# Linear attention with interleaved real and imaginary rows and a shuffle in place of a rotation matmul

**Profile.** The page is one execution under the profiler, slowest core; times in us unless marked ns, Lnnn a source line. Parts: engine busy times, 40 slices in busy tenths (PEclk is TensorE's granted clock), DMA queues, the critical chain, the costliest instruction groups (busy, mean ns, idle before and its releaser), DMA issues.

```text
span 808.9 us, 13053 instructions
## 1 busy us (share of the span) xinstructions
PE 688.4 (85%) x5160; PEld 515.6 (64%) x5160; DVE 613.9 (76%) x1234; ACT 396.5 (49%) x723; POOL 0.2 (0%) x4
## 2 busy tenths in 40 slices
PE   0025737999999988999999898999999999999998
PEld 0024636876656676876656677876657788776575
DVE  4999996899888756799988766799888765541463
ACT  6503055533757644533757653533766424333465
POOL 0000000000000000000000000000000000000000
PEclk9999577999999987999999998999999999999999
DMA  8384452410028461410018561410026540000001
GB/s 326 163 233 118 119 143 55 156 40 0 1 72 226 135 177 41 156 40 1 0 59 228 150 173 41 158 39 1 0 79 184 152 112 10 0 1 1 0 22 40
DMA packets 95837, 73.84 MB, mean 91 GB/s; under 512 B 10912, under 2 KB 87968, under 8 KB 95136
## 3 DMA queue, kind: packets, MB, share of 16 engines
q1 hardware_dynamic: 95776, 73.01, 30.0%
HBM read 49.34 MB, written 23.65 MB: 90 GB/s over the span
## 4 chain that ended last, share of the span: by engine, by line
PE 46%; DVE 33%; DMA 10%; ACT 5%; issue 3%; SPq 3%; DVEq 0%; ACTq 0%
PE wide L1371 6%; DVE cv L1010 5%; PE wide L1342 5%; PE wide L1390 4%; PE wide L1267 4%; PE wide L1332 4%; DVE m L839 3%; DMA out_dram<-h 3%; PE wide L1425 3%; PE wide L1366 3%; DMA heads_dram<-araw 3%; PE bank L1441 2%; PE wide L1279 2%; DMA heads<-heads_dram 2%; DVE heads L1014 2%
## 5 line engine op out<-in xcount | busy, mean ns | idle before, releaser
L1332 PE MATMUL wide<-x_hi_lo,win_hi 128*128 128x384 f32 x384 | 109.0, 353 | 1.5 <-DVE x_hi_lo L972 1.5
L1342 PE MATMUL wide<-heads,wout 128*128 128x384 f32 x256 | 89.6, 493 | 5.8 <-DVE heads L1014 5.8
L1267 PE MATMUL wide<-heads 96*128 96x128 f32 x384 | 58.9, 317 | 26.0 <-DMA heads<-heads_dram 26.0
L1010 DVE SCALAR_TENSOR_TENSOR cv<-h,wconv,cv 128x768 f32<-128x768 f32 x64 | 64.8, 1013 | 12.9 <-ACT cv L595 11.1
L1267 PEld LDWEIGHTS wide<-heads 96*128 96x128 f32 x384 | 54.7, 226 | 31.0 <-DMA heads<-heads_dram 27.5
L1050 DVE TENSOR_REDUCE nmax<-wide 128x1 f32<-128x768 f32 (+2 forms) x96 | 55.2, 616 | 24.7 <-PE wide L1399 24.6
L1332 PEld LDWEIGHTS wide<-x_hi_lo,win_hi 128*128 128x128 f32 x384 | 69.9, 188 | 6.1 <-issue 3.4
L1342 PEld LDWEIGHTS wide<-heads,wout 128*128 128x128 f32 x256 | 46.9, 189 | 37.7 <-DVE heads L1014 11.7
L1254 PE MATMUL wide<-ident,heads 96*128 96x96 f32 x160 | 20.6, 284 | 55.9 <-DMA heads<-heads_dram 55.9
L1390 PE MATMUL wide<-attn 64*128 64x512 f32 (+3 forms) x256 | 65.0, 482 | 2.3 <-ACT attn L618 2.3
L590 ACT ACTIVATE h<-wide 128x384 f32<-128x384 f32 x64 | 29.8, 491 | 71.4 <-DVE heads L1014 40.2
(11 more groups left out here) (138 smaller groups left out, 1389.4 us busy)
## 6 DMA issues: line engine op xcount, KB each, us to landing
heads<-heads_dram SPq DMA_DIRECT2D x96, 192.0 KB, 3.6
araw<-a_in SPq DMA_DIRECT2D x12, 768.0 KB, 6.6
araw<-qk_in SPq DMA_DIRECT2D x12, 768.0 KB, 6.7
heads_dram<-m SPq DMA_DIRECT2D x24, 384.0 KB, 2.8
heads_dram<-araw SPq DMA_DIRECT2D x24, 384.0 KB, 3.2
v<-v_in SPq DMA_DIRECT2D x4, 1536.0 KB, 6.8
out_dram<-h SPq DMA_DIRECT2D x24, 192.0 KB, 4.2
wout<-w_out_t SPq DMA_DIRECT2D x1, 1536.0 KB, 12.0
```

What stands on the lines that cost most here:

```text
L1010: STT(cb, hb[:, tap:tap + S], wconv[:, mt, tap:tap + 1], cb, ALU.mult, ALU.add).then_inc(s_c, 1)
L1267: last = MM(low[2 + quad][:, hh * P:(hh + 1) * P], k_of(c, hd), q_of(c, hd), start=True, stop=True)
L1332: last = MM(low[u % 2][:, 0:NT], w[:, k, mt * P:(mt + 1) * P], xs[:, k, n * NT:(n + 1) * NT], start=(k == 0 and part == 0), stop=(k == KT ...
L1342: last = MM(mlp_bank[u][:, 0:NT], wout[:, mt, k * P:(k + 1) * P], hgate(mt)[:, n * NT:(n + 1) * NT], start=(mt == 0), stop=(mt == MT - 1))
```

**Starting point.**

| what | value |
|---|---|
| time, median of 3 runs | 806.02 us (804.79 to 809.63) |
| span of the profiled execution | 808.9 us |
| PE busy (matmul) | 688.4 us, 85% |
| DVE busy (VectorE) | 613.9 us, 76% |
| ACT busy (ScalarE) | 396.5 us, 49% |
| share of DMA in the chain that ended last | 10% |

**Reference program.**

```python
for t in range(S):                        # S = 768, H = 8 heads, D = 48
    new_re = ar * S_re - ai * S_im        # a = a_re + i a_im, its magnitude capped at 0.999
    new_im = ar * S_im + ai * S_re
    S_re, S_im = (new_re + kv, new_im)    # kv = k_t (outer) v_t
    y[:, :, t] = np.einsum('bhd,bhde->bhe', q[:, :, t], S_re)
# then moe:  relu(x @ w_in), 3-tap conv, sigmoid gate, @ w_out
# then moe2: 4 experts of causal attention, top-2 gates
```

**Modification.** Channel d's real and imaginary rows become rows 2d and 2d+1, in q, k, the state and the decay. The rotation matmul goes, with its constant; VectorE exchanges neighbouring rows by a stream shuffle instead. The sign goes into the decay, which is kept in two variants (part 0: re, -im; part 1: re, +im), stored by two DMAs and loaded by one. The heads of a chunk are loaded by two DMAs of 96 rows, not four of 48.

```diff
@@ -120,10 +119,11 @@
         stage = sb("stage", [P, FF])
-        gp = sb("gp", [P, KT, NC - 1, 2])
+        gp = sb("gp", [P, KT, 2, NC - 1, 2])
         first = sb("first", [P, 2, KT * NC])
         lf = sb("lf", [P, 2, KT * NC])
         gt = sb("gt", [P, 2, KT * NC])
+        gu = sb("gu", [P, 2, KT * NC])
         gcol = sb("gcol", [2 * D, H, (NC - 1) * 2])
...
@@ -418,12 +418,12 @@
                 sp.wait_ge(s_gd, n)
-                sp.dma_start(g_dram[:, c0:c1, :].rearrange("(i p) c r -> p i (c r)", p=P),
-                             gp[:, :, c0:c1, :].rearrange("p i c r -> p i (c r)")).then_inc(s_gs, 16)
-                sp.wait_ge(s_gs, 16 * n)
                 for part in range(2):
-                    sp.dma_start(gcol[part * D:(part + 1) * D, :, 2 * c0:2 * c1],
-                                 g_dram[:, c0:c1, :].rearrange("(h d) c r -> d h (c r)", d=D)).then_inc(s_gl, 16)
+                    sp.dma_start(g_dram[:, part, c0:c1, :].rearrange("(i p) c r -> p i (c r)", p=P),
+                                 gp[:, :, part, c0:c1, :].rearrange("p i c r -> p i (c r)")).then_inc(s_gs, 16)
+                sp.wait_ge(s_gs, 32 * n)
+                sp.dma_start(gcol[:, :, 2 * c0:2 * c1],
+                             g_dram[:, :, c0:c1, :].rearrange("(h d) q c r -> (d q) h (c r)", d=D)).then_inc(s_gl, 16)
 
...
@@ -431,7 +431,7 @@
                     sp.wait_ge(s_pr, 4 * (UNITS * b + u) + n + 1)
-                    dst = qk_dram[x, part, UNIT_CHUNKS * u:UNIT_CHUNKS * (u + 1)].rearrange("c (i p) t -> p (c i) t", p=P)
+                    dst = qk_dram[x, UNIT_CHUNKS * u:UNIT_CHUNKS * (u + 1), :, part].rearrange("c (i p) t -> p (c i) t", p=P)
                     sp.dma_start(dst, tiles(src, u)).then_inc(s_sto[u], 16)
...
@@ -441,9 +441,8 @@
                 for x in range(2):
-                    for part in range(2):
-                        sp.dma_start(qk_slot[part * D:(part + 1) * D, c % SLOTS_A, x, :, :],
-                                     qk_dram[x, part, c].rearrange("(h d) t -> d h t", d=D)).then_inc(s_hd[c % SLOTS_A], 16)
+                    sp.dma_start(qk_slot[:, c % SLOTS_A, x, :, :],
+                                 qk_dram[x, c].rearrange("(h d) q t -> (d q) h t", d=D)).then_inc(s_hd[c % SLOTS_A], 16)
 
...
@@ -875,16 +873,18 @@
 
-                def kept(r):
-                    return gp[:, :, c0:c1, r].rearrange("p i c -> p c i")
+                def kept(part, r):
+
+
+                    return gp[:, :, part, c0:c1, r].rearrange("p i c -> p c i")
 
                 def by_chunk(t):
                     return t.rearrange("p (c i) -> p c i", i=KT)
 
-                n = 12 * (decays(b, u) - 1)
+                n = 14 * (decays(b, u) - 1)
                 dve.wait_ge(s_cum, cum_done(b, u))
                 if n:
-                    dve.wait_ge(s_gs, 16 * (decays(b, u) - 1))
+                    dve.wait_ge(s_gs, 32 * (decays(b, u) - 1))
 
...
@@ -897,15 +897,16 @@
                 fr, fi = (by_chunk(ends(w, 1, c0)) for w in (w_re, w_im))
-                l0, l1, g0, g1 = (by_chunk(temp(t, r)) for t, r in ((lf, 0), (lf, 1), (gt, 0), (gt, 1)))
-                TT(kept(0), fr, l0, ALU.mult).then_inc(s_gm, 1)
+                l0, l1, g0, g1, u0, u1 = (by_chunk(temp(t, r)) for t in (lf, gt, gu) for r in range(2))
+                TT(u0, fr, l0, ALU.mult).then_inc(s_gm, 1)
                 TT(g0, fi, l1, ALU.mult).then_inc(s_gm, 1)
-                TT(kept(1), fr, l1, ALU.mult).then_inc(s_gm, 1)
+                TT(u1, fr, l1, ALU.mult).then_inc(s_gm, 1)
                 TT(g1, fi, l0, ALU.mult).then_inc(s_gm, 1)
                 dve.wait_ge(s_gm, n + 10)
-                TT(kept(0), kept(0), g0, ALU.add).then_inc(s_gm, 1)
-                TT(kept(1), kept(1), g1, ALU.subtract).then_inc(s_gm, 1)
-                dve.wait_ge(s_gm, n + 12)
+                for part in range(2):
+                    TT(kept(part, 0), u0, g0, ALU.add).then_inc(s_gm, 1)
+                    TT(kept(part, 1), *((u1, g1) if part else (g1, u1)), ALU.subtract).then_inc(s_gm, 1)
+                dve.wait_ge(s_gm, n + 14)
                 dve.sem_inc(s_gd, 1)
...
@@ -990,17 +991,18 @@
                 n = (NC - 1) * b + c
+                dve.wait_ge(s_u, n + 1)
+                dve.stream_shuffle(swapped, uu, [i ^ 1 for i in range(32)]).then_inc(s_j, 1)
                 if b == 0 and c in (0, 1, 3):
-                    dve.wait_ge(s_gl, 32 * decays(0, (c + 1) // 2))
+                    dve.wait_ge(s_gl, 16 * decays(0, (c + 1) // 2))
                 elif c == 0:
-                    dve.wait_ge(s_gl, 32 * decays(b, UNITS - 1))
-                dve.wait_ge(s_u, n + 1)
-                TT(by_head(g1), by_head(uu), col(0), ALU.mult).then_inc(s_g1, 1)
+                    dve.wait_ge(s_gl, 16 * decays(b, UNITS - 1))
                 dve.wait_ge(s_j, n + 1)
+                TT(by_head(uu), by_head(uu), col(0), ALU.mult).then_inc(s_g1, 1)
                 new = st[:, (c + 1) % 2, :, 0:D]
-                TT(new, by_head(b7[0:2 * D, 0:DM]), col(1), ALU.mult).then_inc(s_g1, 1)
+                TT(new, by_head(swapped), col(1), ALU.mult).then_inc(s_g1, 1)
                 dve.wait_ge(s_g1, 2 * n + 2)
-                TT(new, new, by_head(g1), ALU.add).then_inc(s_st, 1)
+                TT(new, new, by_head(uu), ALU.add).then_inc(s_st, 1)
 
...
@@ -1279,16 +1281,6 @@
                 last.then_inc(s_z, 1)
-
-            def rotate(b, c):
-                n = (NC - 1) * b + c
-                if c == 0:
-
-                    pe.wait_ge(s_fe[1], PAIRS * b + 1)
-                else:
-                    pe.wait_ge(s_st, n)
-                pe.wait_ge(s_u, n + 1)
-                MM(b7[0:2 * D, 0:DM], rot[:], uu, start=True, stop=True).then_inc(s_j, 1)
 
...
@@ -1458,8 +1450,6 @@
                         transpose_k(b, c + 1, 1)
-                    if c + 1 < NC:
-                        rotate(b, c)
                     outputs(b, c, 0)
...
@@ -1542,9 +1532,6 @@
             c[rows, (5 + r) * P:(6 + r) * P] = later[part]
-    for d in range(D):
-        c[d + D, 7 * P + d] = -1.0
-        c[d, 7 * P + D + d] = 1.0
     return c
...
@@ -1607,8 +1594,8 @@
     out = nc.dram_tensor("out_dram", (B, S, DM), F32, kind="ExternalOutput").ap()
-    g_dram = nc.dram_tensor("decay_dram", (DM, NC - 1, 2), F32, kind="Internal").ap()
-    qk_dram = nc.dram_tensor("heads_dram", (2, 2, NC, DM, CH), F32, kind="Internal").ap()
+    g_dram = nc.dram_tensor("decay_dram", (DM, 2, NC - 1, 2), F32, kind="Internal").ap()
+    qk_dram = nc.dram_tensor("heads_dram", (2, NC, DM, 2, CH), F32, kind="Internal").ap()
     program(nc, *args, out, g_dram, qk_dram)
     r = run_bass_kernel_spmd(nc, [arrays], core_ids=[0])
     return r.results[0]["out_dram"]
```

More of the change, by code:

```diff
@@ L97, in program @@
         cmask = sb("cmask", [P, P])
-        rot = sb("rot", [2 * D, 2 * D])
         tie = sb("tie", [P, E * E])
@@ L149, in program @@
         o += DM
-        g1 = attn[0:2 * D, o:o + DM]
+        swapped = attn[0:2 * D, o:o + DM]
         o += DM
@@ L254, in program @@
         s_u = sem("state_sum")
-        s_j = sem("state_rotated")
+        s_j = sem("state_swapped")
         s_g1 = sem("state_parts")
@@ L459, in _ @@
                 sp.dma_start(dst[:], consts[:, i * P:i * P + k]).then_inc(s_const, 16)
-            sp.dma_start(rot[:], consts[0:2 * D, 7 * P:7 * P + 2 * D]).then_inc(s_const, 16)
             for u in range(1, UNITS):
@@ L1206, in split_w_in @@
                     dve.memset(h[:, r, S + 1:S + 2], 0.0).then_inc(s_edge, 1)
-                dve.wait_ge(s_const, 80)
+                dve.wait_ge(s_const, 64)
                 dve.tensor_copy(mask_h[:], mask_parts).then_inc(s_cast, 1)
@@ L1249, in transpose_k @@
                 if part == 0:
-                    pe.wait_ge(s_hd[c % SLOTS_A], 64 * (2 * b + c // SLOTS_A + 1))
+                    pe.wait_ge(s_hd[c % SLOTS_A], 32 * (2 * b + c // SLOTS_A + 1))
                 if c:
@@ L1504, in main @@
                     final(b, PAIRS - 1, side)
-            pe.wait_ge(s_const, 80)
+            pe.wait_ge(s_const, 64)
             transpose_k(0, 0, 0)
@@ L1532, in constants @@
 def constants():
-    c = np.zeros((P, 7 * P + 2 * D), np.float32)
+    c = np.zeros((P, 7 * P), np.float32)
     token = token_at()
```

**After the run.** The edit cost 1.3% of the run time.

The changed kernel takes 818.0 us (median of four runs, 814.3 to 823.0) against 805.4 us for the kernel before (803.6 to 809.6, four runs): 1.0132 times the time, 95% interval 1.0077 to 1.0186. It is slower by 1.3%. The profiled execution has a span of 821.1 us.

A forecast was written before the change was run, and what follows sets the result against it. The prediction took the SP queue's chain of waits at batch boundaries as the bound (VectorE in the first batch). Its terms, -3.3 - 4.8 + 2.0 + 2.1 = -4.0 us, gave 802 us, range 793 to 810 us.

The forecast's parts named there:

- Rotation taken off the chain: At three batch boundaries, the rotation's two TensorE passes leave the chain, 1.10 us each: -3.3 us; none in the first batch.
- Loads of 96 rows: Head loads at three boundaries and the start: each load waited for gets 1.2 us shorter, -4.8 us.
- Shuffle: VectorE's shuffle lengthens the path to the state's sum in each batch's last chunk: four times 0.5 us, +2.0 us.
- Second decay store: Decay going out in two stores lengthens the wait at three batch boundaries by 0.7 us each, +2.1 us.
- The way to the other side: Second decay store +2.5 us at each of three boundaries, shuffles +5 us, loads nothing back: 815 us; chance 0.08.

The follow-up runs named there:

- The two parts alone: Kernel before with unused 128-byte tiles moving only araw, W and m, ratio 1.0033, or only the heads' tile, ratio 1.0040.

**Why the prediction was wrong.**

The prediction was 802 us, within 1% and on the faster side, from a range of 793 to 810 us; the kernel took 818.0 us against 805.4 us.

**The main cause is an effect that the prediction did not have at all: the deleted constant moved the tiles of q, k and the gates 128 bytes off a 256-byte boundary in SBUF.** The prediction took the rotation's matmul and its wait off the time and did not mention the constant. This constant was 384 bytes of each partition ahead of all large tiles. With the change as made, the ratio to the kernel before is 1.0132; with 128 bytes of unused memory added, which restores the boundary, 1.0012; with 384 bytes, which do so too, 1.0028; with 256 bytes, which do not, 1.0162. And the kernel before, with nothing done to it but 128 bytes of unused memory ahead of the gates' tile, has 1.0119. So 1.0 to 1.2% of the 1.3% is placement; the pair that ran on one chip, 822.7 us with 256 bytes and 811.0 us with 128, even has 1.5%. That is 8 to 12 us.

**How it costs time.** On the boundary a unit store of 384 KB in packets of 512 bytes lands in 3.1 to 3.2 us, off it in 3.8 to 4.0 us (medians of the stores of araw); the head loads of 192 KB in 3.6 and 4.1 us. Both stand one behind the other in the chain in the first batch and at the start of the second and the third, with TensorE waiting. In the first batch the stores of the chain take 3.20 to 3.29 us on the boundary, with one exception of 3.62 us, and 4.16 to 4.20 us off it, in every trace. The Trainium skill, "DMA: Bandwidth & Descriptors", section "How a descriptor splits into AXI transactions", says that reads go in transactions that start at multiples of 256 bytes, and that bytes fetched ahead of the start still cost beats. By that rule, as an estimate, 512 bytes that start 128 bytes past a boundary need three transactions and 20 beats, not two and 16. This agrees in direction with the stores, which read SBUF and got slower by 20 to 30%. That a destination in SBUF off the boundary costs as well (3.6 to 4.1 us) the runs show; that section speaks of reads. That beats are what the stores lose time by is not shown.

**TensorE's clock follows the matmul at one place, not the placement.** From the arrival of the fourth chunk's heads in the second batch to the MLP, the kernel after has a mean granted clock of 0.64 of 2.4 GHz:

```profile
core 0: us, PE busy (x) PEld busy (x) DVE busy (x) ACT busy (x) POOL busy (x), PEclk, DMA share, GB/s
302.00:340.00 38.00, 34.42 (x375) 30.98 (x376) 23.10 (x49) 12.74 (x21) 0.00 (x0) 0.64 0.26 69
```

In the kernel before the same work (299 to 333 us) has 0.81. Sixteen state products that take 1.49 us at the upper level take 2.73 us at the lower one, 1.2 GHz. Ahead of both stretches TensorE had waited for the heads, 5.97 us after and 3.76 us before, but the longer wait does not explain the level: with 128 bytes of padding the wait was only 3.06 us and these products ran at the lower level all the same, and in the kernel before with the decay stored twice it was 5.41 us and they ran at the upper one. What goes with the level is the matmul. In the second batch these products ran at the upper level in 12 of the 13 kernels that have a matmul at the rotation's place (the exception is the one with the layout alone), and at the lower level in all five that have none; in the third batch, at the upper level in all 13 and in two of the five. The kernel with 384 bytes of padding, without the matmul and with it:

```profile
300.00:337.50 37.50, 34.29 (x374) 30.82 (x375) 23.13 (x49) 12.63 (x20) 0.00 (x0) 0.64 0.19 55
298.00:332.00 34.00, 28.82 (x379) 25.03 (x380) 22.89 (x49) 12.51 (x20) 0.00 (x0) 0.83 0.25 71
```

So leaving out a matmul there left TensorE longer at its lower level. These are single traces, and over whole kernels the matmul put back gained nothing: the ratio rose from 1.0028 to 1.0078, and in the changed kernel as made it stayed (1.0132 and 1.0127). Over the executions of one and the same kernel 0.01 of mean granted clock goes with some 4.5 us of time; the medians are 0.954 for the changed kernel and 0.960 for the kernel before. How much of the loss this is, and how much of it the placement brings about, was not isolated.

**The terms of the sum**, one by one. Except for the shuffle they were counted at three batch starts taken as alike. These are not alike: in the kernel before TensorE waited 3.76 us for the fourth chunk's heads in the second batch, 1.72 us in the third and 0.04 us in the last. There the chain holds no transfer, but the rotation, chunk for chunk:

```profile
646.89 0.65 PE bank L1291 x2
...
652.81 0.65 PE bank L1291 x2
...
656.98 1.98 PE wide L1267 x16
...
659.62 0.65 PE bank L1291 x2
...
666.43 0.65 PE bank L1291 x2
```

- Rotation taken off the chain, three times 1.10 us, -3.3 us: miscounted. The chain of the kernel before holds it eight times, 7.5 us in all: twice in the first batch, where the prediction counted none, once each in the second and third, and four times in the last. Taking it off gave less than that: a matmul of its shape, put back with its result unused, cost 0.5% (4 us) in the kernel with 384 bytes of padding, at the edge of the noise, and nothing in the changed kernel as made. The lower clock above is a likely reason, not a shown one.
- Loads of 96 rows, four times 1.2 us, -4.8 us: too large. Two issues fewer did save 1.0 us (1.40 us from the end of the wait to the last issue before, 0.37 us after). But the prediction priced a load of 384 KB like a store of that size, 3.2 us; on the boundary such loads land in 4.6 to 4.9 us, against 3.6 us for one of 192 KB. And in the last batch of the kernel before TensorE does not wait for the fourth chunk's. With the interleaved layout alone and four loads the kernel took 808.2 us, ratio 1.0035; with the loads of 96 rows as well, the matmul kept and the decay stored once, 805.8 us, ratio 0.9981. The step between is 0.5%, 4 us, the net against the kernel before 0.2%, 1.5 us; both intervals include no change.
- Shuffle, four times 0.5 us, +2.0 us: perhaps too small. Its 580 ns are close to the estimate of 0.55 us, and the chain of the changed kernel holds it five times (2.9 us), that with 128 bytes of padding six times. Added to the kernel before it costs 0.50% (0.12 to 0.87%), 4 us, an interval of 1 to 7 us that includes the term.
- Second decay store, three times 0.7 us, +2.1 us: not refuted. Alone, in the kernel before, it costs 0.47% (0.16 to 0.79%), 3.8 us, an interval of 1.3 to 6.4 us. In the traces the decay is out 0.5, 0.5 and 1.0 us later after its first issue in the changed kernel than before, in the second, third and last batch.

With the tiles back on the boundary the change measures +0.1 to +0.3%, no difference that can be told, where the sum said -0.5%. So the mis-sized terms make 5 to 6 us and the missing term 8 to 12 us. The range failed by the second: with the tiles back in place the kernel takes 806 us times 1.0012 to 1.0028, 807 to 808 us, inside the range. The way to the other side that the prediction named, a dear decay store and a dear shuffle with loads that give nothing back, is not what happened. That its 815 us lies near 818.0 us is luck; besides, half of 20 shuffles of 1 us are 10 us and not 5, so by its own prices it comes to 820 us.

**What to carry to other kernels.**

Before costing a change, look at what it adds to and deletes from the allocation, not only at what it does to the instructions: adding or deleting a tile whose size is no multiple of 256 bytes moves all tiles behind it to another place modulo 256, and with them sources and destinations of DMAs with short packets. Where a transfer that was not touched lands later than before, compare addresses before instructions; one unused tile of 128 bytes is the test. Allocate the tiles of frequent short-packet DMAs first, so that later edits can't move them, or check that they start at a multiple of 256 bytes. And read each place that a sum counts: here three batch starts were taken as alike, and at one of them nothing waited.

**What the runs showed of the hardware.**

- A DMA between DRAM and SBUF in packets of 512 bytes depends on where its tile lies in SBUF: shifts by 128 and by 384 bytes from the fast place slow it, a shift by 256 bytes does not. Stores of 384 KB land in 3.2 and 3.8 us at the median (3.2 and 4.2 us in the chain of the first batch), loads of 192 KB in 3.6 and 4.1 us, and loads of 384 KB in 4.6 to 4.9 and 5.1 to 5.3 us. Other offsets than 128 bytes were not tried, and loads of 192 KB into every second partition landed in 3.5 us off the boundary.
- It adds up to about 1% of a whole kernel in which DMA was 10% of the chain. The two parts alone have 0.33% and 0.40%, together 0.94%; a kernel with h, cv and attn moved by the same 128 bytes has 0.07%, which is no difference.
- A matmul of 96x96 by 384 columns at the place of the rotation goes with an earlier return of TensorE's clock to its upper level: 0.83 and not 0.64 of 2.4 GHz from the heads' arrival to the MLP, in one trace each of two kernels that differ by it alone. The time of the whole kernel did not gain by it.
- A stream shuffle of 96x384 in f32 takes 580 ns on VectorE, little more than a product of the same size (548 to 554 ns).
- Two DRAM layouts of the same 512-byte packets, in planes or alternating, store equally fast: 3.2 us.
